# Queries and keys stacked apart, a rebuilt routing, and expert outputs finished by halves

**Profile.** How to read it: one execution, slowest core, us unless ns; L and a number is a source line. 1 busy time by engine, 2 the same in 40 slices (tenths; PEclk the granted TensorE clock), 3 DMA queues, 4 the chain that set the end, 5 groups by cost and what they waited for, 6 DMA issues and landing times.

```text
span 1013.5 us, 15070 instructions
## 1 busy us (share of the span) xinstructions
PE 824.6 (81%) x5092; PEld 749.4 (74%) x5092; DVE 627.4 (62%) x1122; ACT 478.4 (47%) x804; POOL 93.4 (9%) x135
## 2 busy tenths in 40 slices
PE   2455305778868789299999959999999999999998
PEld 1233205767768678289999949999989999999997
DVE  5999997767878685777878754443343333433433
ACT  7877755456655652645656523333333233333221
POOL 4000022000000000133434320000000000000000
PEclk9656657889988799579999979999999999999999
DMA  8711116767776665847576530010010100000000
GB/s 247 227 22 14 23 23 171 189 180 193 199 194 192 182 192 183 316 145 287 198 279 223 194 125 1 1 63 1 1 62 0 39 23 0 32 1 1 32 1 32
DMA packets 80562, 113.67 MB, mean 112 GB/s; under 512 B 33249, under 2 KB 56033, under 8 KB 80129
## 3 DMA queue, kind: packets, MB, share of 16 engines
q1 hardware_dynamic: 77056, 102.42, 34.0%
q0 software_dynamic: 3456, 10.62, 3.1%
HBM read 73.56 MB, written 17.69 MB: 90 GB/s over the span
## 4 chain that ended last, share of the span: by engine, by line
PE 57%; DVE 2%; DMA 1%; issue 1%; SPq 0%; ACT 0%; DVEq 0%; POOL 0%; ACTq 0%; POOLq 0%
PE psD L1666 8%; PE psD L1665 8%; PE psD L1667 8%; PE psT L1665 5%; PE psT L1667 5%; PE psT L1666 5%; PE psS L1665 5%; PE psS L1666 4%; PE psS L1667 4%; PE psY L1667 1%; PE psY L1665 1%; PE psY L1666 1%; DMA xl<-final 1%; PE psX L1713 1%; PE psY L1659 1%
## 5 line engine op out<-in xcount | busy, mean ns | idle before, releaser
L1479 DVE TENSOR_TENSOR r<-rl 128x512 f32<-128x512 f32 x96 | 66.5, 692 | 158.2 <-ACT rl L1060 158.2
L1060 ACT ACTIVATE rl<-psD 128x512 f32<-128x512 f32 x96 | 57.3, 597 | 199.1 <-PE psD L1667 198.1
L1665 PE MATMUL psD<-xlT_hi,wi_hi 128*128 128x512 f32 x288 | 115.2, 400 | 2.3 <-DMA xl<-final 2.3
L1666 PE MATMUL psD<-xlT_lo,wi_hi 128*128 128x512 f32 x288 | 114.1, 396 | 0.0
L1667 PE MATMUL psD<-xlT_hi,wi_lo 128*128 128x512 f32 x288 | 113.1, 393 | 0.0
L1206 DVE TENSOR_TENSOR h_lo<-r,h_hi 128x512 fp32r<-128x512 f32 x96 | 66.5, 692 | 65.9 <-ACT h_hi L1063 65.9
L1063 ACT CAST h_hi<-r 128x512 fp32r<-128x512 f32 x96 | 59.6, 621 | 72.7 <-DVE r L1479 72.7
L1530 PE MATMUL psT<-ident,QKt 128*128 128x128 f32 x160 | 29.0, 340 | 59.1 <-DMA QKt<-QKu 59.1
L1530 PEld LDWEIGHTS psT<-ident,QKt 128*128 128x128 f32 x160 | 22.9, 174 | 62.7 <-DMA QKt<-QKu 47.8
L1665 PE MATMUL psT<-wo_hi,h_hi 128*128 128x384 f32 x192 | 64.9, 338 | 0.0
L1666 PE MATMUL psT<-wo_lo,h_hi 128*128 128x384 f32 x192 | 64.9, 338 | 0.0
(11 more groups left out here) (226 smaller groups left out, 2060.9 us busy)
## 6 DMA issues: line engine op xcount, KB each, us to landing
QKt<-QKu SPq DMA_DIRECT2D x88, 192.0 KB, 3.7
w1r<-in_moe_w SPq DMA_DIRECT2D x9, 1536.0 KB, 6.4
w2r<-in_moe_w SPq DMA_DIRECT2D x8, 1536.0 KB, 7.7
A<-in_decay SPq DMA_DIRECT2D x16, 576.0 KB, 4.8
ovs<-in_over SPq DMA_DIRECT2D x24, 256.0 KB, 4.0
uns<-in_under SPq DMA_DIRECT2D x24, 256.0 KB, 4.1
vs<-in_v SPq DMA_DIRECT2D x24, 256.0 KB, 4.3
rows<-xs SPq DMA_DIRECT2D x24, 192.0 KB, 3.5
```

The lines of the kernel that those rows point to most:

```text
L1060: nc.scalar.activation(rl[:, :], bank[4 + n % 2], ACT.Relu).then_inc(s_rl, 1)
L1479: dve.tensor_tensor(r2[:, n % 2, :], rl[:, :], rl[:, :], ALU.mult).then_inc(s_r2, 1)
L1665: pe.matmul(out, left[0], right[0], start=first, stop=False)
L1666: pe.matmul(out, left[0], right[1], start=False, stop=False)
```

**Timings so far.**

- median of 3 runs: 1014.04 us (1012.65 to 1014.48)
- the profiled execution: 1015.23 us, its span 1013.5 us
- busy over the span: PE 824.6 us (81%), DVE 627.4 (62%), ACT 478.4 (47%), POOL 93.4 (9%)
- from 200 to 300 us (second stage): PE 77.58 us, DVE 74.64, ACT 58.56; clock 0.90; DMA share 0.71
- from 425 to 450 us (third to fourth stage): PE 19.83 us, DVE 15.71; clock 0.61; DMA share 0.58
- from 650 us on (fifth stage): PE 358.88 of 363.00 us; clock 1.00
- QKt<-QKu transfers: 88, of 192.0 KB, 3.7 us from issue to landing

**Reference program.**

```python
# 1. linear attention with a decayed complex state, B=4, H=8, S=768, D=48
scale = np.minimum(mag, 0.999) / (mag + 1e-06)          # mag = |a|
for t in range(S):
    S_re, S_im = ar * S_re - ai * S_im + kv[t], ar * S_im + ai * S_re
    y[:, :, t] = einsum('bhd,bhde->bhe', q[:, :, t], S_re)
# 2. routing: N=3072 tokens of 384, E=8 experts, F=1024, top 1
do_compute = x @ w_skip > 0
e_idx = np.argmax(xc @ w_gate, axis=1); gate_w = its softmax
h = np.maximum(xc[mask] @ w1[e], 0.0)
out[do_compute] = xc + gate_w * (h @ w2[e])
# 3. a feed-forward of 2048 over all tokens
return (np.maximum(x @ w_in, 0.0) ** 2) @ w_out
```

**Patch.** Over and under halves of queries and keys, stacked together by four transfers a chunk, become separate tensors: the keys are multiplied and stacked by four transfers, the queries later by four more, each of half the size; the division is now done for both, in place. In the routing the running count over the 24 columns of tokens is formed on VectorE before the matmuls, the total of each expert comes from a matmul of its own, and fewer index operations follow; the gate table is made after the transposes of the first tile. w_out is loaded after the first w1 and split later. Matmuls whose result isn't used (`spin`) are put among the routing's steps and after the last expert tile. The second product of a tile runs over one half of its tokens and then the other, and each half is scattered by itself. In the fifth stage the wait for the next tile's load stands behind the fourth of its blocks. The diff, cut to its core:

```diff
+            def stack_q(i):
                 u = i % 2
-                sp.wait_ge(s_uu, i + 1)
-                sp.wait_ge(s_ou, i + 1)
+                sp.wait_ge(s_qu, i + 1)
                 if i >= 2:
-                    sp.wait_ge(s_tr, updates(i - 2))
                     sp.wait_ge(s_sc, i - 1)
                     if carries(i - 2):
                         sp.wait_ge(s_cr, carries(i - 2))
                 for h in range(2):
                     for s in range(2):
-                        sp.dma_start(QKt[lanes(s, i), u, h].rearrange("p c b t -> p (c b t)"),
-                                     QKu[lanes(h, i), u, s].rearrange("p a x t -> p (a x t)")).then_inc(s_qk[u], 16)
+                        sp.dma_start(Qt[lanes(s, i), u, h].rearrange("p c t -> p (c t)"), Qu[lanes(h, i), s, :]
+                                     ).then_inc(s_qr[u], 16)
+
+            def stack_k(i):
+                u = i % 2
+                sp.wait_ge(s_ku, i + 1)
+                if i >= 2:
+                    sp.wait_ge(s_tr, updates(i - 2))
+                    sp.wait_ge(s_sc, i - 1)
+                for h in range(2):
+                    for s in range(2):
+                        sp.dma_start(Kt[lanes(s, i), u, h].rearrange("p c t -> p (c t)"), Ku[lanes(h, i), s, :]
+                                     ).then_inc(s_kr[u], 16)
...
+            for b in range(L // SPREAD - 1):
                 spread(b)
-            load_under(2)
-            load_over(2)
-            stack(0)
+            stack_q(0)
+            load_q(2)
+            stack_k(0)
+            load_k(2)
+            spread(L // SPREAD - 1)
...
                         load_v(i + VB - 1)
+                    if i + 2 < NT:
+                        stack_k(i + 2)
                     if i + 4 < NT:
-                        load_over(i + 4)
+                        load_k(i + 4)
                     if i >= 1:
                         store(i - 1)
                     if i + 2 < NT:
-                        stack(i + 2)
+                        stack_q(i + 2)
                     if i + 4 < NT:
-                        load_under(i + 4)
+                        load_q(i + 4)
...
             sp.wait_ge(s_eid, 1)
             load_w1(0)
+            wo_weights()
+            sp.wait_ge(s_ntile, 1)
...
-                gp.wait_ge(s_xo, i * SUB + 2 * SUB)
-                gp.sem_inc(s_tick, 1)
                 for n in range(SUB):
+                    gp.wait_ge(s_xo, i * SUB + SUB + n + 1)
+                    gp.sem_inc(s_tick, 1)
...
                 dve.wait_ge(s_inv, i + 1)
-                dve.wait_ge(s_ov[u], 16 * (i // 2 + 1))
+                dve.wait_ge(s_k[u], 16 * (i // 2 + 1))
+                dve.wait_ge(s_q[u], 16 * (i // 2 + 1))
+                for h, x in enumerate((qs, ks)):
+                    part = x[:, u, :].rearrange("p (c h t) -> p c h t", c=PAIRS, h=2)[:, :, h]
+                    dve.scalar_tensor_tensor(out=part, in0=inv[:, :].rearrange("p (c h t) -> p c h t", c=PAIRS, h=2)[:, :, h],
+                                             scalar=-1.0, in1=part, op0=ALU.mult, op1=ALU.mult).then_inc(s_kin, 1)
+
+            def keys(i):
+                dve.wait_ge(s_kin, 2 * i + 2)
                 if i >= 1:
-                    dve.wait_ge(s_ou, i)
-                dve.scalar_tensor_tensor(out=kin[:, :], in0=inv[:, :], scalar=-1.0, in1=ovs[:, u, :],
-                                         op0=ALU.mult, op1=ALU.mult).then_inc(s_kin, 1)
-
-            def scaled(i, x, kind, done):
+                    dve.wait_ge(s_kr[(i - 1) % 2], 64 * ((i - 1) // 2 + 1))
+                dve.tensor_tensor(Ku[:, :, :], Pc[:, i % 3], bc(ks[:, i % 2, :], 1, 2), ALU.mult).then_inc(s_ku, 1)
+
+            def queries(i):
                 u = i % 2
-                if i >= 2:
-                    dve.wait_ge(s_qk[u], 64 * (i // 2))
-                dve.tensor_tensor(QKu[:, u, :, :, kind, :], Pc[:, i % 3].rearrange("p s (a t) -> p s a t", t=L),
-                                  bc(x.rearrange("p (a t) -> p a t", t=L), 1, 2), ALU.mult).then_inc(done, 1)
-
-            def overs(i):
-                dve.wait_ge(s_kin, i + 1)
-                scaled(i, kin[:, :], 0, s_ou)
-
-            def unders(i):
-                dve.wait_ge(s_pc, i + 1)
-                dve.wait_ge(s_un[i % 2], 16 * (i // 2 + 1))
-                scaled(i, uns[:, i % 2, :], 1, s_uu)
+                dve.wait_ge(s_kin, 2 * i + 1)
+                if i >= 1:
+                    dve.wait_ge(s_qr[(i - 1) % 2], 64 * ((i - 1) // 2 + 1))
+                dve.tensor_tensor(Qu[:, :, :], Pc[:, i % 3], bc(qs[:, u, :], 1, 2), ALU.mult).then_inc(s_qu, 1)
...
-            then(dve.tensor_tensor(oh[:, :, :], desc[:, :, :], bc(mark[:, :], 2, E), ALU.is_equal))
+            then(dve.tensor_tensor(by_expert(oh), desc[:, :, :], bc(mark[:, :], 1, E), ALU.is_equal))
+            dve.wait_ge(s_rk, 2)
+            then(dve.tensor_tensor_scan(line(inc), carry[:, :, :].rearrange("p e t -> p (e t)"), line(oh), 0.0,
+                                        ALU.mult, ALU.add))
+            then(dve.memset(one_e[:, :], 1.0))

             dve.wait_ge(s_ex, 1)
             then(dve.tensor_reduce(total[:, :], ex[:, :, :], AX.X, ALU.add))
             then(dve.tensor_scalar(total[:, :], total[:, :], 1e-9, None, ALU.add))
             then(dve.reciprocal(gate[:, :], total[:, :]))
-            then(dve.tensor_copy(gate_hi[:, :], gate[:, :]))
-            then(dve.tensor_tensor(gate_lo[:, :], gate[:, :], gate_hi[:, :].bitcast(F32), ALU.subtract))
-            dve.wait_ge(s_rk, 3)
-
-            tot_ps = bank[4][:, NT * E:2 * NT * E].rearrange("p (e t) -> p e t", e=E)
-            rank_ps = bank[4][:, 0:NT * E].rearrange("p (t e) -> p t e", e=E)
+            dve.wait_ge(s_rk, 4)
             dve.wait_ge(s_rank, 1)
-            cum = ex[:, :, :].rearrange("p t e -> p (t e)").rearrange("p (e t) -> p e t", e=E)
-            then(dve.tensor_tensor_scan(cum.rearrange("p e t -> p (e t)"), carry[:, :, :].rearrange("p e t -> p (e t)"),
-                                        bank[4][:, NT * E:2 * NT * E], 0.0, ALU.mult, ALU.add))
-            then(dve.tensor_tensor(cnt[:, :, :], bc(cum[:, :, NT - 1], 2, N // SL), thr[:, :, :], ALU.is_gt))
+            then(dve.tensor_tensor(cnt[:, :, :], bc(bank[6][:, 0:E], 2, N // SL), thr[:, :, :], ALU.is_gt))
             then(dve.tensor_reduce(cnt_e[:, :], cnt[:, :, :], AX.X, ALU.add))
-            then(dve.memset(one_e[:, :], 1.0))
             then(dve.tensor_tensor_scan(cum_e[:, :], one_e[:, :], cnt_e[:, :], 0.0, ALU.mult, ALU.add))
             then(dve.tensor_tensor(cmpj[:, :, :], tj[:, :, :], bc(cum_e[:, :], 1, TT), ALU.is_ge))
             then(dve.tensor_reduce(eidf[:, :], cmpj[:, :, :], AX.X, ALU.add))
-            then(dve.tensor_scalar(eid[:, :], eidf[:, :], float(E - 1), None, ALU.min))
-            then(dve.tensor_scalar(ntile[:, :], cum_e[:, E - 1:E], 1.0, None, ALU.max))
-            dve.sem_inc(s_eid, 1)
-            dve.sem_inc(s_ntile, 1)
+            dve.tensor_scalar(eid[:, :], eidf[:, :], float(E - 1), None, ALU.min).then_inc(s_eid, 1)
             then(dve.tensor_tensor(base_e[:, :], cum_e[:, :], cnt_e[:, :], ALU.subtract))
-            then(dve.tensor_tensor(cum, cum, tot_ps, ALU.subtract))
-            then(dve.tensor_tensor(acc[:, :, :], rank_ps, cum.rearrange("p e t -> p t e"), ALU.add))
-            then(dve.scalar_tensor_tensor(out=acc[:, :, :], in0=bc(base_e[:, :], 1, NT), scalar=float(SL),
-                                          in1=acc[:, :, :], op0=ALU.mult, op1=ALU.add))
-            then(dve.tensor_tensor(acc[:, :, :], acc[:, :, :], oh[:, :, :], ALU.mult))
-            then(dve.tensor_reduce(slot[:, :], acc[:, :, :], AX.X, ALU.add))
+            dve.tensor_scalar(ntile[:, :], cum_e[:, E - 1:E], 1.0, None, ALU.max).then_inc(s_ntile, 1)
+            dve.wait_ge(s_rank, 2)
+            then(dve.scalar_tensor_tensor(out=by_expert(acc), in0=bc(base_e[:, :], 2, NT), scalar=float(SL),
+                                          in1=bank[4][:, 0:NT * E].rearrange("p (e t) -> p e t", e=E),
+                                          op0=ALU.mult, op1=ALU.add))
+            then(dve.tensor_tensor(line(acc), line(acc), line(oh), ALU.mult))
+            then(dve.tensor_reduce(slot[:, :], by_token(acc), AX.X, ALU.add))

             then(dve.tensor_scalar(pos_i[:, :], slot[:, :], -1.0, None, ALU.add))
-            then(dve.tensor_scalar(pos_b[:, :], pos_i[:, :], 7, None, ALU.arith_shift_right))
+            dve.tensor_scalar(pos_b[:, :], pos_i[:, :], 7, None, ALU.arith_shift_right)
             then(dve.tensor_scalar(pos_a[:, :], pos_i[:, :], P - 1, None, ALU.bitwise_and))
-            then(dve.tensor_scalar(pos_s[:, :], pos_i[:, :], SL - 1, None, ALU.bitwise_and))
-            then(dve.tensor_scalar(rest[:, :], pos_b[:, :], 0.0, None, ALU.add))
-            then(dve.tensor_scalar(slot[:, :], pos_a[:, :], 0.0, None, ALU.add))
```

(168 more changed lines are left out.)

90 lines of the change are left out of this document (43 added, 47 removed).

**Effect.** The kernel now needs 3.0% less time.

The kernel after took 983.83 us (median of four runs, 982.30 to 989.10; a fifth execution took 979.45) against 1014.26 us before: a ratio of 0.970, 95% interval 0.966 to 0.974.

What follows compares the result with a forecast made beforehand. The prediction took a loop two chunks long in the chunk stage to bound the kernel, the keys' turn waiting for the stacked pair. Gains of 16 + 5 + 4 + 1 = 26 us of 1014 gave 988 us, 8 times in 10 between 969 and 1004.

Steps and rivals of the forecast that it cites:

- the four terms: Gains forecast over the whole kernel: chunk stage 16 us, routing 5, between experts and last stage 4, earlier stacking 1.
- The chunk stage: Stage of 24 chunks, about 240 us: keys leaving right after their own product save 0.7 us a chunk, about 16 us.
- The step: The prediction made before measuring, for the whole kernel: 988 us, 0.87 chance of faster by over 0.2%.
- The routing: Between chunk stage and experts: shorter chain saves 4 us, awake TensorE perhaps 2; gate matmuls give back 2 to 3; net 5.
- the warm TensorE: In the routing: matmuls that keep TensorE awake were to save perhaps 2 us more.
- The handover from the experts to the last stage: Before the last stage: early half scatter 1.3 us, second load not awaited 1.2, warm TensorE some 1.5; net 4.
- the second load: Before the last stage's first matmul: this 4.46 us load is no longer waited for, saving 1.2 us.
- Stacking ahead of the last group of the transfers that spread the running products: Stacking placed ahead of the last spread: one more us gained.
- The rival that would have made the kernel slower: Chunk stage: thirteen issues a chunk fill the queue, queries late, 0.7 us longer each; 1021 us; chance of slower 0.10.

**Why the prediction was right.**

The forecast was 988 us, between 969 and 1004; the kernel took 983.83. Direction, range and main mechanism held, the sizes of the four terms did not.

**The chunk stage: the mechanism held, the sum lacked a term.** The step said that a loop of two chunks bounds this stage, because the turn (TensorE's transpose) of the keys had to wait for a pair that VectorE finished only after the queries' product, and that keys sent off first would shorten it. This is the main cause of the measured outcome, and the runs show it: the kernel before with the chunk stage's change alone took 984.7 us, and the kernel after with one wait added, the turn held back until the queries are stacked too, took 1015.3 us, the time of the kernel before.

The step put 0.7 us on a chunk, 16 us in all, with 1.2 us as the bound, all of it waiting. The stage fell from 245.7 to 221.1 us, about 1.0 us a chunk, and to 214.0 to 217.2 us in four more profiles of kernels with the same chunk stage, 1.2 to 1.3 us a chunk. Split by TensorE's own time, the waiting that fell away was 13.1 to 15.5 us in these five profiles, 0.5 to 0.6 us a chunk, so a little less than the step put on it. The rest is a term that the sum put at nothing: the same 1824 matmuls were busy for 198.2 us at a granted clock of 0.89 before, and for 180.0 to 187.9 us at 0.93 to 0.97 after. The higher clock goes with the early turn, as it was 0.87 and the matmuls took 202.4 us with the one wait put back; that the clock alone accounts for the shorter matmuls was not isolated. So 16 us was near as a forecast of the waiting (14.2 us in the profiled execution) and 9 us short as a forecast of the stage.

The costs of twice the transfers did not show in their landing, but in the queue that issues them: it was issuing for 57 of 100 us before and for 89 of 100 after. What is left shows as 13.0 us of waiting ahead of the scores and 8.2 us ahead of the query product, per 100 us.

**The routing: the sum was wrong, the net was 0.9 us and not 5.** That operations leave VectorE's chain was right, and so was the warm TensorE: 6.4 us were won up to the table. The step then charged 2 to 3 us for the 24 gate matmuls put behind the transposes of the first tile, and credited the 2.29 us for VectorE's split of w_in into high and low parts that left the same place. The charge was too small, and the credit brought nothing: with that split put back there the routing took 33.2 us, as without it. With those matmuls moved back ahead of the transposes, where TensorE idled for 5.38 us, the routing took 28.1 us instead of 33.2, so their place, with VectorE's products for them behind the split of w1, costs 5.1 us. They ran for 5.33 us at the low clock (0.50), and the sum and the read of the tile count follow them.

**The handover from the experts to the last stage: 4 us forecast, 0.8 found (15.4 to 14.6 us).** Sending half of the last scatter early worked, as its last issue began 1.6 us after the last expert product instead of 3.0. Leaving out the wait for the second load worked too, as the first product now waits for VectorE instead. Two parts failed. TensorE's clock was not held: the 36 matmuls without a use ended at 565.5 us, the clock was 1.00 until 569 us and 0.50 when the first products came at 572 us, and these took 0.63 us each as before. And I had not looked at what the moved splits of w_in would stand beside: they stretched the last scatter's issue from 0.98 to 2.20 us, and from its issue to its landing it took 4.95 us instead of 2.57. With the splits put back where they stood, the issue took 0.98 us again and the handover 12.1 instead of 14.6 us (13.0 to 14.5 us in four other kernels with the splits beside the scatter), and there the products ran at the full clock from the second on (0.39 us).

**Stacking ahead of the last group of the transfers that spread the running products: 1 us forecast, none shown.** The first turn came at 159.6 instead of 159.9 us, no more than it varies (159.1 to 160.0 us in six kernels with this order, 159.7 and 159.9 in two without it), and the second at 175.5 instead of 166.7. By the fifth turn the kernels stood level (202.3 and 201.8 us), so the whole gain of the chunk stage was made after that.

The rival that would have made the kernel slower, a queue filled by thirteen issues a chunk that makes queries late, is there in part: the queue is issuing for 89 of 100 us, and the scores and the query product wait. It did not carry the day, because what these waits add is less than the turn's wait that fell away, 22.8 of 100 us before and 1.1 after. The sum was helped by luck: the routing, the handover and the earlier stacking were forecast at 10 us together and made 1.9 us in the profiles (all of the change but the chunk stage's part made 2.5 us in the times, between 4 us faster and 1 us slower), and the clock in the chunk stage filled the gap.

**What to carry to other kernels.**

Where a transfer feeds two consumers, look which part of it the earlier one needs, and send that part on its own as soon as it exists; the price of more, smaller transfers is then read from how much of its time the issuing queue is taken, as their landing times alone don't show it. When a wait of TensorE falls away, look at its granted clock too: here the same matmuls became shorter, by 10 to 18 us of a stage's gain of 25 to 32. A stage that wins time up to one point has won nothing until the next engine can start: put an engine's extra work into a wait that it has, and not behind it. Before an operation is moved off one path, look which transfers or engines its new place lies beside.

**What the runs showed of the hardware.**

VectorE's tensor_tensor on two operands in SBUF held up GpSimd. In five kernels with the w_in splits (three operations of 2.28 us) beside the last scatter its issue took 2.20 to 2.21 us, in the three without 0.98 us. The copy of a 128x2 index took 0.18 us with no such operation beside it. Where it began during a split, as it did behind the last scatter in all eight kernels, it ended within 0.1 us of the end of that split, after 0.58 to 2.22 us. In the kernel after the copy alone, then the splits and the copy beside the third of them (start us, us):

```profile
545.69 0.18 POOL L801 COPY sidx<-tabi 128x2 int32 x1 [3.21 <-DMA final<-xres,sidx]
...
558.19 6.68 DVE L1215 TENSOR_TENSOR wi_lo<-wi_raw,wi_hi 128x2048 fp32r<-128x2048 f32 x3
564.32 0.60 POOL L801 COPY sidx<-tabi 128x2 int32 x1 [2.99 <-DMA final<-xres,sidx]
```

The splits end at 564.87 us and the copy at 564.92. The Trainium skill, page "SBUF — State Buffer", section "SBUF: two separate sides", describes the port pair shared by VectorE and GpSimd as an exclusive lock, taken also by a VectorE operation with two SBUF inputs against a GpSimd operation that reads SBUF. The copy agrees with it. The scatter's issue agrees for the first split only: it began at 559.12 us and ended at 561.32 us, 0.85 us after the first split (558.19 to 560.47 us) and while the second ran.

The granted clock outlasted the matmuls without a use, but not up to the first products. In the kernel after it was 1.00 until 569 us, though these had ended at 565.5 us and six transposes were all that TensorE did since; it was 0.50 from 570 to 575 us. In the kernel with the splits of w_in put back, and the shorter handover, it was 1.00 from 558 to 570 us.
